# The order of three fp32r passes and their waits, and two reduction chains in three parts, in an attention and two-MLP kernel

## The chip, the cores and the metric

The kernel runs on one core of a Trainium2 chip. Its time is the device time of one execution in microseconds. TensorE is called PE, its weight loads PEld, VectorE DVE, ScalarE ACT, GpSimd POOL and SyncE SP, as in the profile.

## The reference

12,288 queries of 128 channels attend to 768 pooled keys, and the result goes through two MLPs of width 2,048:

```python
kv_pool = kv.reshape(B, H // r, r, W // r, r, C).mean(axis=(2, 4))     # r = 4: 768 keys
kv_flat = kv_pool.reshape(B, -1, C) @ w_sr
k = v = kv_flat
s = scale * (q @ k.transpose(0, 2, 1))
s = s - s.max(-1, keepdims=True)
a = np.exp(s)
a /= a.sum(-1, keepdims=True) + 1e-09
x = a @ v                                                  # (12288, 128)
h = x @ w_in;  y = (max(h, 0) + alpha * min(h, 0)) @ w_out     # first MLP
h = y @ w_in2; out = (h * sigmoid(1.702 * h)) @ w_out2         # second MLP
```

All data are float32.

## The kernel before

Everything is transposed: channels or features on the 128 partitions, tokens along the row. There are 24 tiles of 512 tokens. A product in full precision is three passes of fp32r matmuls, since each operand is split in a high part (a cast to fp32r) and a low part (the rest, made by a subtraction): high weights with the high operand (L713, in `up` L758), high weights with the low operand (L714, L761), low weights with the high operand (L715, L762). Each pass has a weight load of its own.

A tile is two MLP phases. In each, PE goes through 16 chunks of 128 features: `up(f)` makes a chunk of the hidden layer in one of the four banks of `ps_h`, ACT applies the function and makes `g_hi`, DVE makes `g_lo`, and three chunks later (`LAG`) `down(f)` adds the chunk into `ps_y1` or `ps_y2`. In the first MLP ACT makes `g_hi` directly (L436) and DVE `g_lo` (L606). In the second one ACT makes `g_full` (L440), the cast to `g_hi` is ACT's for odd chunks (L444) and DVE's for even ones (L614), and `g_lo` is DVE's (L616). Before `down(f)` PE waits for `g_split`, that is for `g_lo` of the chunk. The alpha of the first MLP is folded into the weights and a small product `mix`.

The attention of the next tile runs between these chunks, at places written out by hand. In the first MLP: ACT's exponentials of tile t+1 (`EXP_AT`), their low parts `a_lo` on DVE (L601), three of the six attention chunks on PE (`attend`, the other three after the last `down`), POOL's additions of the exponentials in `exp_sum`, and DVE's copy `q_hi` of new queries (L523, at chunk 6). In the second one: the six chunks of scores of the tile after (`SCORES_AT`), which ACT copies to SBUF and DVE reduces to `running_max` (L554), and two chains on DVE. `inverse_sums` (after chunk 6) brings `exp_sum` to one reciprocal per token, `token_max` (after chunk 11) brings `running_max` to one maximum per token. Both go through `over_squares`: a transpose in 32 x 32 squares, a reduction, three small copies; and then small operations, each waiting for the one before. Their rows go to DRAM and come back spread over all partitions on SP's queue, whose order is queries, sums, maxima, store of the output. POOL then subtracts the maximum from the six chunks of scores (L339), and ACT's exponentials wait for that. Between the MLPs DVE divides by the sums: `y_full` (L626), `y_hi` (L628), `y_lo` (L630).

PE, DVE, ACT and POOL each run the tile's program in order; tiles 1 to 21 are a loop.

Of the kernel before, what the change touches and what calls it, by code (L numbers as in the profile page):

```python
# [7 lines left out]
ALU = mybir.AluOpType  # L8
ACT = mybir.ActivationFunctionType
AX = mybir.AxisListType  # L10
# [7 lines left out]
RING = 4  # L18
A_RING = 4
KV_KEYS = 64  # L20
KV_RING = 4
DMA = 16
# [3 lines left out]
def attention_mlp_kernel(  # L26
# [15 lines left out]
    CH = FF // P  # L42
    KC = KEYS // P
    TILES = N // TOK
    UPS = 2 * CH
    SCALE = float(C) ** -0.5
    EPS = 1e-09
# [11 lines left out]
    QUERIES_AT = 6  # L59
    SCORES_AT = {2: 0, 4: 1, 5: 2, 7: 3, 8: 4, 10: 5}  # L60
    ATTENDED_AT = 4
    SUMS_AT = 6
    MAX_AT = 11
    FIRST_SUMS_AT = 9
    W2_HI_AT = {3: 0, 4: 1, 5: 2, 6: 3, 8: 4, 10: 5, 12: 6, 14: 7}
    CAST_ON_ACT = (1, 3, 5, 7, 9, 11, 13, 15)

    SQ = 32
    GROUPS = P // SQ
    STRIPS = TOK // SQ  # L70
# [3 lines left out]
    with ExitStack() as ctx:  # L74
# [9 lines left out]
        ps_h = psum("ps_h", [P, RING, 512])  # L84
        ps_x = psum("ps_x", [P, 512])
        ps_s = psum("ps_s", [P, 512])
        ps_y1 = psum("ps_y1", [P, 512])
        ps_y2 = psum("ps_y2", [P, 512])
# [7 lines left out]
        v_hi = sb("v_hi", [P, KC, C], F32R)  # L96
        v_lo = sb("v_lo", [P, KC, C], F32R)
        up_hi = [sb(f"up{m}_hi", [P, FF], F32R) for m in range(2)]
        up_lo = [sb(f"up{m}_lo", [P, FF], F32R) for m in range(2)]
        down_hi = [sb(f"down{m}_hi", [P, FF], F32R) for m in range(2)]  # L100
        down_lo = [sb(f"down{m}_lo", [P, FF], F32R) for m in range(2)]
# [16 lines left out]
        g_hi = sb("g_hi", [P, RING, TOK], F32R)  # L118
        g_lo = sb("g_lo", [P, RING, TOK], F32R)
# [104 lines left out]
        def cols(b):  # L224
            return slice(b * P, (b + 1) * P)
# [4 lines left out]
        def first(t):  # L230
            return isinstance(t, int) and t == 0
# [18 lines left out]
        def casts_before(f, on_act):  # L250
            return sum((j in CAST_ON_ACT) == on_act for j in range(f))
# [265 lines left out]
        def _(dve):  # L517
# [36 lines left out]
                nc.vector.tensor_tensor(running_max[:], s_sb[:, 0, :] if c == 1 else running_max[:], s_sb[:, c, :],  # L554
                                        ALU.max).then_inc(chunk_max_done, 1)

            def over_squares(src, parts, op, steps, before):


                nc.vector.transpose(squares, src[:]).then_inc(steps, 1)  # L560
                dve.wait_ge(steps, before + 1)
                nc.vector.tensor_reduce(parts[:, 0:STRIPS], squares.rearrange("p (c j) -> p c j", j=SQ), AX.X,  # L562
                                        op).then_inc(steps, 1)
                dve.wait_ge(steps, before + 2)
                for g in range(1, GROUPS):
                    nc.vector.tensor_copy(parts[0:SQ, g * STRIPS:(g + 1) * STRIPS],
                                          parts[g * SQ:(g + 1) * SQ, 0:STRIPS]).then_inc(steps, 1)
                dve.wait_ge(steps, before + GROUPS + 1)

            def token_max(b):  # L570

                before = b * STEPS
                dve.wait_ge(chunk_max_done, b * (KC - 1) + (KC - 1))
                over_squares(running_max, parts_max, ALU.max, max_steps, before)
                nc.vector.tensor_reduce(lines_max[:, 0:STRIPS], parts_max[0:SQ, :].rearrange("p (g c) -> p c g", g=GROUPS),
                                        AX.X, ALU.max).then_inc(max_steps, 1)
                dve.wait_ge(max_steps, before + STEPS)
                if not first(b):
                    dve.wait_ge(max_stored, b * DMA)
                nc.vector.transpose(row_max[:], lines_max[:]).then_inc(row_max_made, 1)  # L580

            def inverse_sums(u):
                before = u * STEPS
                dve.wait_ge(exp_sum_done, u * (KC - 1) + (KC - 1))
                over_squares(exp_sum, parts_sum, ALU.add, sum_steps, before)
                nc.vector.tensor_reduce(denom[:], parts_sum[0:SQ, :].rearrange("p (g c) -> p c g", g=GROUPS), AX.X,
                                        ALU.add).then_inc(sum_steps, 1)
                dve.wait_ge(sum_steps, before + STEPS)
                nc.vector.tensor_scalar(denom[:], denom[:], EPS, None, ALU.add).then_inc(denom_done, 1)
                dve.wait_ge(denom_done, u + 1)  # L590
                nc.vector.reciprocal(lines_inv[:, 0:STRIPS], denom[:]).then_inc(inv_done, 1)
                dve.wait_ge(inv_done, u + 1)
                if not first(u):
                    dve.wait_ge(inv_stored, u * DMA)
                nc.vector.transpose(row_inv[:], lines_inv[:]).then_inc(row_inv_made, 1)

            turned = ps_h[:, 2, :].rearrange("p (b k) -> p b k", b=BLOCKS)

# [33 lines left out]
            def tile(t, attend, score):  # L632
                for f in range(LAG, CH):
                    relu_lo(t, f)
                    if score and f == QUERIES_AT:
                        queries_hi(t + 1)
                    if first(t) and f == FIRST_SUMS_AT:
                        inverse_sums(0)
                    if attend and f in LO_AT:
                        weights_lo(t + 1, LO_AT[f])  # L640
                for c in range(len(LO_AT), KC if attend else 0):
                    weights_lo(t + 1, c)

                divide(t)
                for f in range(CH):
                    gelu_parts(t, f)
                    if attend and f == ATTENDED_AT:
                        attended_lo(t + 1)
                    if attend and f == SUMS_AT:
                        inverse_sums(t + 1)  # L650
                    if score and SCORES_AT.get(f, 0) >= 1:
                        chunk_max(t + 1, SCORES_AT[f])
                    if score and f == MAX_AT:
                        token_max(t + 1)
                if attend:
                    for f in range(LAG):
                        relu_lo(t + 1, f)
# [33 lines left out]
                        dve.wait_ge(scores0_out, KC)  # L691
                    nc.vector.tensor_tensor(s0(c), s0(c), ps_h[:, 3, :], ALU.subtract).then_inc(diff0_done, 1)
            dve.wait_ge(lines_cleared, 2)
            token_max(0)
            attended_lo(0)
            dve.wait_ge(mix_hi_made, 1)
            nc.vector.tensor_tensor(mix_lo[:], mix_ps, f32(mix_hi[:]), ALU.subtract).then_inc(mix_split, 1)
# [11 lines left out]

        @block.tensor  # L710
        def _(pe):
            def passes(out, w_hi_ap, w_lo_ap, m_hi_ap, m_lo_ap, start, stop):
                nc.tensor.matmul(out, w_hi_ap, m_hi_ap, start=start, stop=False)  # L713
                nc.tensor.matmul(out, w_hi_ap, m_lo_ap, start=False, stop=False)  # L714
                return nc.tensor.matmul(out, w_lo_ap, m_hi_ap, start=False, stop=stop)  # L715

            def keys_values(c):
                pe.wait_ge(pooled_made, (c + 1) * (P // KV_KEYS))
# [26 lines left out]
            def attend(u, c):  # L745
                if c == 0 and first(u):
                    pe.wait_ge(scores0_out, KC)
                pe.wait_ge(a_split, u * KC + (c + 1))
                passes(ps_x[:], v_hi[:, c, :], v_lo[:, c, :], a_hi[:, c % A_RING, :], a_lo[:, c % A_RING, :],
                       c == 0, c == KC - 1).then_inc(attended, 1)  # L750

            def up(t, m, f):
                src_hi, src_lo = ((x_hi, x_lo), (y_hi, y_lo))[m]
                if first(t) and f % (CH // PIECES) == 0:
                    pe.wait_ge((up0_lo_made, w2_lo)[m], f // (CH // PIECES) + 1)
                if f == 0:
                    pe.wait_ge((x_hi_made, y_hi_made)[m], t + 1)
                nc.tensor.matmul(ps_h[:, f % RING, :], up_hi[m][:, cols(f)], src_hi[:], start=True, stop=False)  # L758
                if f == 0:
                    pe.wait_ge((x_split, y_split)[m], t + 1)  # L760
                nc.tensor.matmul(ps_h[:, f % RING, :], up_hi[m][:, cols(f)], src_lo[:], start=False, stop=False)  # L761
                nc.tensor.matmul(ps_h[:, f % RING, :], up_lo[m][:, cols(f)], src_hi[:], start=False,  # L762
                                 stop=True).then_inc(up_done, 1)

            def down(t, m, f):
                if first(t) and f % (CH // PIECES) == 0:
                    pe.wait_ge((down0_lo_made, w2_lo)[m], f // (CH // PIECES) + 1 + m * PIECES)
                if f == 0 and m == 1 and not first(t):
                    pe.wait_ge(out_made, t)
                pe.wait_ge(g_split, t * UPS + (m * CH + f + 1))  # L770
                step = passes((ps_y1, ps_y2)[m][:], down_hi[m][:, cols(f)], down_lo[m][:, cols(f)],
                              g_hi[:, f % RING, :], g_lo[:, f % RING, :], f == 0, f == CH - 1)
                if f == CH - 1:
                    step.then_inc(y_complete, 1)

# [93 lines left out]
```

## Time and profile before

| | |
|---|---|
| median of 3 runs | 1328.65 us (1327.99 to 1331.34) |
| the profiled execution | 1329.05 us |
| its span, first to last instruction | 1327.2 us |
| PE busy | 1288.1 us, 97% |
| PEld busy | 1046.1 us, 79% |
| DVE busy | 992.1 us, 75% |
| ACT busy | 909.8 us, 69% |
| POOL busy | 409.5 us, 31% |

Matmuls overlap in the profile: one of 512 columns is shown as 0.39 us long while the next starts 0.23 us after it. A short wait of PE does not show as idle PE for that reason; it shows in the distance of the starts, and in the idle time before a weight load.

### The profile page before, as it was taken

The page shows a single profiled execution, that of the slowest core. Times are in us where ns is not written, and L with a number is a line of the kernel's source. Part 1 is how long each engine was busy: PE and PEld are TensorE (multiplying, and loading weights), DVE is VectorE, ACT ScalarE, POOL GpSimd, SP SyncE. Part 2 cuts the span into 40 slices and gives each one's busy share as a digit, 9 for nine tenths or more (in the row PEclk, how much of TensorE's full clock was granted, in tenths as well). Part 3 has the DMA queues.
Part 4 walks back from the last instruction along what each step waited for, and adds up shares of the span by engine and source line. Part 5 has one row for each costly group of instructions (what it writes and reads, how often), then busy time and mean ns, then how long its engine had stood idle before and what let it go on. Part 6 is the DMA issues. An engine that isn't in the chain of part 4 may idle for free.

```text
span 1327.2 us, 18973 instructions
## 1 busy us (share of the span) xinstructions
PE 1288.1 (97%) x5608; PEld 1046.1 (79%) x5608; DVE 992.1 (75%) x1759; ACT 909.8 (69%) x1570; POOL 409.5 (31%) x305
## 2 busy tenths in 40 slices
PE   5689999999999999999999999999999999999998
PEld 3478888888888888888888888888888888888886
DVE  6997867768678677687786776877867768778665
ACT  3567667776776667767766677677666776776665
POOL 1773142241331422413314224133042241340400
PEclk9799999999999999999999999999999999999999
DMA  8201000000010000000100000000001000000000
GB/s 283 100 17 32 9 24 24 14 26 20 12 32 8 24 24 16 24 24 8 32 8 24 26 14 24 24 8 32 9 22 29 10 24 24 8 24 12 13 16 8
DMA packets 17935, 36.81 MB, mean 28 GB/s; under 512 B 3456, under 2 KB 3584, under 8 KB 17280
## 3 DMA queue, kind: packets, MB, share of 16 engines
q1 hardware_dynamic: 17488, 33.47, 7.8%
q10 hardware_dynamic: 432, 3.15, 0.6%
q8 instruction: 8, 0.13, 0.0%
q14 instruction: 7, 0.06, 0.0%
HBM read 30.22 MB, written 6.39 MB: 28 GB/s over the span
## 4 chain that ended last, share of the span: by engine, by line
PE 86%; DVE 10%; ACT 3%; issue 1%; DMA 1%; SPq 0%; POOL 0%; DVEq 0%; ACTq 0%
PE ps_y L713 13%; PE ps_y L714 12%; PE ps_y L715 12%; PE ps_h L761 12%; PE ps_h L762 12%; PE ps_h L758 11%; PE ps_x L713 2%; DVE g_lo L616 2%; PE ps_x L715 2%; PE ps_x L714 2%; PE ps_s L713 2%; PE ps_s L715 2%; PE ps_s L714 2%; DVE parts_max L562 1%; DVE pooled L560 1%; ACT g_full L440 1%
## 5 line engine op out<-in xcount | busy, mean ns | idle before, releaser
L606 DVE SCALAR_TENSOR_TENSOR g_lo<-ps_h,g_hi 128x512 fp32r<-128x512 f32 x384 | 262.8, 690 | 207.3 <-ACT g_hi L436 204.8
L339 POOL TENSOR_TENSOR s_sb<-s_sb,max_sb 128x512 f32<-128x512 f32 x138 | 174.5, 1301 | 655.2 <-DMA max_sb<-max_row 655.2
L440 ACT ACTIVATE g_full<-ps_h 128x512 f32<-128x512 f32 x384 | 229.7, 599 | 192.5 <-PE ps_h L762 181.5
L436 ACT ACTIVATE g_hi<-ps_h 128x512 fp32r<-128x512 f32 x384 | 227.1, 596 | 157.6 <-PE ps_h L762 157.1
L713 PE MATMUL ps_y<-g_hi,down_hi 128*128 128x512 f32 x768 | 302.1, 393 | 6.1 <-DVE g_lo L606 2.9
L714 PE MATMUL ps_y<-g_lo,down_hi 128*128 128x512 f32 x768 | 299.2, 390 | 0.0
L715 PE MATMUL ps_y<-g_hi,down_lo 128*128 128x512 f32 x768 | 299.1, 389 | 0.0
L616 DVE TENSOR_TENSOR g_lo<-g_full,g_hi 128x512 fp32r<-128x512 f32 x384 | 260.0, 688 | 38.3 <-ACT g_hi L444 31.7
L713 PEld LDWEIGHTS ps_y<-g_hi,down_hi 128*128 128x128 f32 x768 | 144.1, 188 | 46.6 <-DVE g_lo L616 12.4
L353 POOL TENSOR_TENSOR exp_sum<-exp_sum,s_sb 128x512 f32<-128x512 f32 x92 | 140.2, 1524 | 91.9 <-ACT s_sb L426 91.4
L715 PEld LDWEIGHTS ps_y<-g_hi,down_lo 128*128 128x128 f32 x768 | 144.2, 188 | 30.4
L714 PEld LDWEIGHTS ps_y<-g_lo,down_hi 128*128 128x128 f32 x768 | 144.2, 188 | 28.9
L761 PE MATMUL ps_h<-y_lo,up_hi 128*128 128x512 f32 x384 | 151.3, 394 | 0.9 <-DVE y_lo L630 0.9
L758 PE MATMUL ps_h<-y_hi,up_hi 128*128 128x512 f32 x384 | 149.6, 390 | 1.2 <-DVE y_hi L628 1.2
L758 PE MATMUL ps_h<-x_hi,up_hi 128*128 128x512 f32 x384 | 149.7, 390 | 0.0
L762 PE MATMUL ps_h<-y_hi,up_lo 128*128 128x512 f32 x384 | 149.7, 390 | 0.0
L761 PE MATMUL ps_h<-x_lo,up_hi 128*128 128x512 f32 x384 | 149.6, 390 | 0.0
L762 PE MATMUL ps_h<-x_hi,up_lo 128*128 128x512 f32 x384 | 149.4, 389 | 0.0
L444 ACT CAST g_hi<-g_full 128x512 fp32r<-128x512 f32 x192 | 119.4, 622 | 6.1
L601 DVE TENSOR_TENSOR a_lo<-s_sb,a_hi 128x512 fp32r<-128x512 f32 x138 | 113.0, 819 | 10.6 <-ACT a_hi L432 10.6
L614 DVE CAST g_hi<-g_full 128x512 fp32r<-128x512 f32 x192 | 81.2, 423 | 37.3 <-ACT g_full L440 35.2
L432 ACT CAST a_hi<-s_sb 128x512 fp32r<-128x512 f32 x138 | 86.0, 623 | 4.4
(142 smaller groups left out, 1714.4 us busy)
## 6 DMA issues: line engine op xcount, KB each, us to landing
kv_raw<-kvT SPq DMA_DIRECT2D x12, 512.0 KB, 5.5
inv_sb<-inv_row SPq DMA_DIRECT2D x24, 256.0 KB, 3.0
outT<-out_sb SPq DMA_DIRECT2D x24, 256.0 KB, 2.0
q_raw<-qT SPq DMA_DIRECT2D x23, 256.0 KB, 2.7
max_sb<-max_row SPq DMA_DIRECT2D x23, 256.0 KB, 3.1
w_raw<-w_in SPq DMA_DIRECT2D x1, 1024.0 KB, 8.0
w_raw<-w_out SPq DMA_DIRECT2D x1, 1024.0 KB, 9.9
g_full<-w_in1T ACTq DMA_DIRECT2D x1, 1024.0 KB, 5.2
```

The source lines that it names most:

```text
L339: nc.gpsimd.tensor_tensor(s_sb[:, c, :], s_sb[:, c, :], max_sb[:], ALU.subtract).then_inc(diff_done, 1)
L353: nc.gpsimd.tensor_tensor(exp_sum[:], (scores_of(u, 0) if c == 1 else exp_sum[:]), scores_of(u, c), ALU.add).then_inc(exp_sum_done, 1)
L436: nc.scalar.activation(g_hi[:, f % RING, :], ps_h[:, f % RING, :], ACT.Relu).then_inc(act_done, 1)
L440: nc.scalar.activation(g_full[:, f % RING, :], ps_h[:, f % RING, :], ACT.Gelu_apprx_sigmoid).then_inc(act_done, 1)
L606: nc.vector.scalar_tensor_tensor(g_lo[:, f % RING, :], ps_h[:, f % RING, :], 0.0, f32(g_hi[:, f % RING, :]), ALU.max, ALU.subtract).then_i ...
L616: nc.vector.tensor_tensor(g_lo[:, f % RING, :], g_full[:, f % RING, :], f32(g_hi[:, f % RING, :]), ALU.subtract).then_inc(g_split, 1)
L713: nc.tensor.matmul(out, w_hi_ap, m_hi_ap, start=start, stop=False)
L714: nc.tensor.matmul(out, w_hi_ap, m_lo_ap, start=False, stop=False)
L715: return nc.tensor.matmul(out, w_lo_ap, m_hi_ap, start=False, stop=stop)
L758: nc.tensor.matmul(ps_h[:, f % RING, :], up_hi[m][:, cols(f)], src_hi[:], start=True, stop=False)
L761: nc.tensor.matmul(ps_h[:, f % RING, :], up_hi[m][:, cols(f)], src_lo[:], start=False, stop=False)
L762: nc.tensor.matmul(ps_h[:, f % RING, :], up_lo[m][:, cols(f)], src_hi[:], start=False, stop=True).then_inc(up_done, 1)
```

## The change

Three things. The three passes of every product are ordered high weights with high operand, low weights with high operand, high weights with low operand. In `down`, `attend` and `up(0)` the wait for the low part of the operand stands in front of the third pass alone, and `down` and `attend` get a wait for the high part in front of the first (`up(0)` has one already). And `inverse_sums` and `token_max` are cut in three parts (transpose; reduction; the rest), which stand after chunks 5, 6, 7 and after chunks 11, 12, 13 of the second MLP. `inverse_sums` is cut in the same way as `token_max`; where the chains run outside the second MLP, their three parts follow one another as before.

```diff
-    SUMS_AT = 6
-    MAX_AT = 11
+    SUMS_AT = (5, 6, 7)
+    MAX_AT = (11, 12, 13)
...
-            def over_squares(src, parts, op, steps, before):
-
-
-                nc.vector.transpose(squares, src[:]).then_inc(steps, 1)
-                dve.wait_ge(steps, before + 1)
-                nc.vector.tensor_reduce(parts[:, 0:STRIPS], squares.rearrange("p (c j) -> p c j", j=SQ), AX.X,
-                                        op).then_inc(steps, 1)
+
+
+            def over_groups(parts, steps, before):
                 dve.wait_ge(steps, before + 2)
                 for g in range(1, GROUPS):
                     nc.vector.tensor_copy(parts[0:SQ, g * STRIPS:(g + 1) * STRIPS],
                                           parts[g * SQ:(g + 1) * SQ, 0:STRIPS]).then_inc(steps, 1)
                 dve.wait_ge(steps, before + GROUPS + 1)
 
-            def token_max(b):
+            def token_max(b, part):
 
                 before = b * STEPS
-                dve.wait_ge(chunk_max_done, b * (KC - 1) + (KC - 1))
-                over_squares(running_max, parts_max, ALU.max, max_steps, before)
...
+                if part == 0:
+                    dve.wait_ge(chunk_max_done, b * (KC - 1) + (KC - 1))
+                    nc.vector.transpose(squares, running_max[:]).then_inc(max_steps, 1)
+                elif part == 1:
+                    dve.wait_ge(max_steps, before + 1)
+                    nc.vector.tensor_reduce(parts_max[:, 0:STRIPS], squares.rearrange("p (c j) -> p c j", j=SQ), AX.X,
+                                            ALU.max).then_inc(max_steps, 1)
+                else:
+                    over_groups(parts_max, max_steps, before)
...
+                    nc.vector.transpose(row_max[:], lines_max[:]).then_inc(row_max_made, 1)
...
-                    if attend and f == SUMS_AT:
-                        inverse_sums(t + 1)
+                    if attend and f in SUMS_AT:
+                        inverse_sums(t + 1, SUMS_AT.index(f))
                     if score and SCORES_AT.get(f, 0) >= 1:
                         chunk_max(t + 1, SCORES_AT[f])
-                    if score and f == MAX_AT:
-                        token_max(t + 1)
+                    if score and f in MAX_AT:
+                        token_max(t + 1, MAX_AT.index(f))
...
+            def passes_hi(out, w_hi_ap, w_lo_ap, m_hi_ap, start):
+                nc.tensor.matmul(out, w_hi_ap, m_hi_ap, start=start, stop=False)
+                nc.tensor.matmul(out, w_lo_ap, m_hi_ap, start=False, stop=False)
+
+            def pass_lo(out, w_hi_ap, m_lo_ap, stop):
+                return nc.tensor.matmul(out, w_hi_ap, m_lo_ap, start=False, stop=stop)
+
             def passes(out, w_hi_ap, w_lo_ap, m_hi_ap, m_lo_ap, start, stop):
-                nc.tensor.matmul(out, w_hi_ap, m_hi_ap, start=start, stop=False)
-                nc.tensor.matmul(out, w_hi_ap, m_lo_ap, start=False, stop=False)
-                return nc.tensor.matmul(out, w_lo_ap, m_hi_ap, start=False, stop=stop)
+                passes_hi(out, w_hi_ap, w_lo_ap, m_hi_ap, start)
+                return pass_lo(out, w_hi_ap, m_lo_ap, stop)
...
+                pe.wait_ge(a_hi_made, u * KC + (c + 1))
+                passes_hi(ps_x[:], v_hi[:, c, :], v_lo[:, c, :], a_hi[:, c % A_RING, :], c == 0)
                 pe.wait_ge(a_split, u * KC + (c + 1))
-                passes(ps_x[:], v_hi[:, c, :], v_lo[:, c, :], a_hi[:, c % A_RING, :], a_lo[:, c % A_RING, :],
-                       c == 0, c == KC - 1).then_inc(attended, 1)
+                pass_lo(ps_x[:], v_hi[:, c, :], a_lo[:, c % A_RING, :], c == KC - 1).then_inc(attended, 1)
...
-                nc.tensor.matmul(ps_h[:, f % RING, :], up_hi[m][:, cols(f)], src_hi[:], start=True, stop=False)
+                passes_hi(ps_h[:, f % RING, :], up_hi[m][:, cols(f)], up_lo[m][:, cols(f)], src_hi[:], True)
                 if f == 0:
                     pe.wait_ge((x_split, y_split)[m], t + 1)
-                nc.tensor.matmul(ps_h[:, f % RING, :], up_hi[m][:, cols(f)], src_lo[:], start=False, stop=False)
-                nc.tensor.matmul(ps_h[:, f % RING, :], up_lo[m][:, cols(f)], src_hi[:], start=False,
-                                 stop=True).then_inc(up_done, 1)
+                pass_lo(ps_h[:, f % RING, :], up_hi[m][:, cols(f)], src_lo[:], True).then_inc(up_done, 1)
...
+                if m == 0:
+                    pe.wait_ge(act_done, t * UPS + (f + 1))
+                elif f in CAST_ON_ACT:
+                    pe.wait_ge(act_cast, t * CASTS_ACT + (casts_before(f, True) + 1))
+                else:
+                    pe.wait_ge(dve_cast, t * CASTS_DVE + (casts_before(f, False) + 1))
+                passes_hi(out, down_hi[m][:, cols(f)], down_lo[m][:, cols(f)], g_hi[:, f % RING, :], f == 0)
                 pe.wait_ge(g_split, t * UPS + (m * CH + f + 1))
-                step = passes((ps_y1, ps_y2)[m][:], down_hi[m][:, cols(f)], down_lo[m][:, cols(f)],
-                              g_hi[:, f % RING, :], g_lo[:, f % RING, :], f == 0, f == CH - 1)
+                step = pass_lo(out, down_hi[m][:, cols(f)], g_lo[:, f % RING, :], f == CH - 1)
```

## Rows read from the trace of the kernel before

**Rows 1.** The page, part 2: granted TensorE clock in 40 slices, in tenths.
```profile
PEclk9799999999999999999999999999999999999999
```

**Rows 2.** One tile by windows: length, busy us (instructions) of each engine, clock, DMA.
```profile
590.01:643.01 53.00, 52.87 (x233) 43.12 (x231) 39.54 (x73) 37.39 (x65) 16.28 (x12) 1.00 0.07 20
```

**Rows 3.** Timeline, an undisturbed chunk: start us, us, engine, line, operation.
```profile
600.04 0.39 PE L758 MATMUL ps_h<-x_hi,up_hi 128*128 128x512 f32 x1
...
600.04 0.19 PEld L761 LDWEIGHTS ps_h<-x_lo,up_hi 128*128 128x128 f32 x1
...
600.49 0.39 PE L762 MATMUL ps_h<-x_hi,up_lo 128*128 128x512 f32 x1
...
600.72 0.39 PE L713 MATMUL ps_y<-g_hi,down_hi 128*128 128x512 f32 x1
...
601.40 0.39 PE L758 MATMUL ps_h<-x_hi,up_hi 128*128 128x512 f32 x1
```

**Rows 4.** Waits of the weight loads: us in total, times, longest us.
```profile
PEld ps_y L713 <- DVE g_lo L616: 12.4, 23, 0.6
...
PEld ps_h L761 <- DVE y_lo L630: 6.4, 23, 1.1
...
PEld ps_s L713 <- ACT s_sb L419: 4.6, 22, 0.2
```

**Rows 5.** Timeline, the end of the second MLP: DVE, then PE.
```profile
639.03 0.70 DVE L560 STREAM_TRANSPOSE pooled<-running_max 128x512 f32<-128x512 f32 x1
...
641.50 0.39 DVE L614 CAST g_hi<-g_full 128x512 fp32r<-128x512 f32 x1
...
641.92 1.29 DVE L616 TENSOR_TENSOR g_lo<-g_full,g_hi 128x512 fp32r<-128x512 f32 x2
...
642.15 0.39 PE L762 MATMUL ps_h<-y_hi,up_lo 128*128 128x512 f32 x1
...
642.67 0.50 PE L713 MATMUL ps_y<-g_hi,down_hi 128*128 128x512 f32 x1
...
644.87 0.40 PE L758 MATMUL ps_h<-x_hi,up_hi 128*128 128x512 f32 x1
```

**Rows 6.** Timeline, the start of the second MLP, PE.
```profile
619.08 0.39 PE L758 MATMUL ps_h<-y_hi,up_hi 128*128 128x512 f32 x1
...
619.27 0.19 PEld L761 LDWEIGHTS ps_h<-y_lo,up_hi 128*128 128x128 f32 x1 [0.22 <-DVE y_lo L630]
...
619.61 0.40 PE L762 MATMUL ps_h<-y_hi,up_lo 128*128 128x512 f32 x1
```

**Rows 7.** Timeline, PE: waits in the first and the last tile.
```profile
53.75 0.50 PE L713 MATMUL ps_x<-a_hi,v_hi 128*128 128x512 f32 x1 [0.32 <-DVE a_lo L601]
...
54.55 3.74 PE L824 MATMUL ps_y<-down_full,g_full 128*128 128x128 f32 x32
...
78.17 0.50 PE L713 MATMUL ps_y<-g_hi,down_hi 128*128 128x512 f32 x1 [2.86 <-DVE g_lo L606]
...
88.89 0.50 PE L761 MATMUL ps_h<-y_lo,up_hi 128*128 128x512 f32 x1 [0.68 <-DVE y_lo L630]
...
92.58 0.47 PE L713 MATMUL ps_y<-g_hi,down_hi 128*128 128x512 f32 x1 [0.21 <-DVE g_lo L616]
...
1323.23 0.50 PE L713 MATMUL ps_y<-g_hi,down_hi 128*128 128x512 f32 x1
```

**Rows 8.** Timeline: subtractions of the maximum (POOL), first exponential (ACT).
```profile
646.30 7.54 POOL L339 TENSOR_TENSOR s_sb<-s_sb,max_sb 128x512 f32<-128x512 f32 x6 [29.90 <-DMA max_sb<-max_row]
...
654.41 0.62 ACT L426 ACTIVATE s_sb<-s_sb 128x512 f32<-128x512 f32 x1
```

**Rows 9.** The copies of the queries: ns min/median/max, first and last start.
```profile
L523 DVE CAST q_hi<-q_raw x23: 417/417/1520, 14.7 to 1183.8; 128x512 fp32r<-128x512 f32 x23
```

**Rows 10.** The page, part 5: busy us, mean ns, idle before.
```profile
L606 DVE SCALAR_TENSOR_TENSOR g_lo<-ps_h,g_hi 128x512 fp32r<-128x512 f32 x384 | 262.8, 690 | 207.3 <-ACT g_hi L436 204.8
...
L436 ACT ACTIVATE g_hi<-ps_h 128x512 fp32r<-128x512 f32 x384 | 227.1, 596 | 157.6 <-PE ps_h L762 157.1
```

More of the change, by code:

```diff
@@ L568, in over_squares @@
                 dve.wait_ge(steps, before + GROUPS + 1)
-            def token_max(b):
+            def token_max(b, part):
                 before = b * STEPS
-                dve.wait_ge(chunk_max_done, b * (KC - 1) + (KC - 1))
-                over_squares(running_max, parts_max, ALU.max, max_steps, before)
[L575 to L580, printed above, removed]
@@ L582, in inverse_sums @@
-            def inverse_sums(u):
-                before = u * STEPS
[L584 to L595, printed above, removed]
+                if part == 0:
[7 more added lines that the diff above has]
+                    over_groups(parts_max, max_steps, before)
+                    nc.vector.tensor_reduce(lines_max[:, 0:STRIPS],
+                                            parts_max[0:SQ, :].rearrange("p (g c) -> p c g", g=GROUPS), AX.X,
+                                            ALU.max).then_inc(max_steps, 1)
+                    dve.wait_ge(max_steps, before + STEPS)
+                    if not first(b):
+                        dve.wait_ge(max_stored, b * DMA)
+                    nc.vector.transpose(row_max[:], lines_max[:]).then_inc(row_max_made, 1)
@@ new lines, in inverse_sums @@
+            def inverse_sums(u, part):
+                before = u * STEPS
+                if part == 0:
+                    dve.wait_ge(exp_sum_done, u * (KC - 1) + (KC - 1))
+                    nc.vector.transpose(squares, exp_sum[:]).then_inc(sum_steps, 1)
+                elif part == 1:
+                    dve.wait_ge(sum_steps, before + 1)
+                    nc.vector.tensor_reduce(parts_sum[:, 0:STRIPS], squares.rearrange("p (c j) -> p c j", j=SQ), AX.X,
+                                            ALU.add).then_inc(sum_steps, 1)
+                else:
+                    over_groups(parts_sum, sum_steps, before)
+                    nc.vector.tensor_reduce(denom[:], parts_sum[0:SQ, :].rearrange("p (g c) -> p c g", g=GROUPS), AX.X,
+                                            ALU.add).then_inc(sum_steps, 1)
+                    dve.wait_ge(sum_steps, before + STEPS)
+                    nc.vector.tensor_scalar(denom[:], denom[:], EPS, None, ALU.add).then_inc(denom_done, 1)
+                    dve.wait_ge(denom_done, u + 1)
+                    nc.vector.reciprocal(lines_inv[:, 0:STRIPS], denom[:]).then_inc(inv_done, 1)
+                    dve.wait_ge(inv_done, u + 1)
+                    if not first(u):
+                        dve.wait_ge(inv_stored, u * DMA)
+                    nc.vector.transpose(row_inv[:], lines_inv[:]).then_inc(row_inv_made, 1)
@@ L637, in tile @@
                     if first(t) and f == FIRST_SUMS_AT:
-                        inverse_sums(0)
+                        for part in range(3):
+                            inverse_sums(0, part)
                     if attend and f in LO_AT:
@@ L693, in _ @@
             dve.wait_ge(lines_cleared, 2)
-            token_max(0)
+            for part in range(3):
+                token_max(0, part)
             attended_lo(0)
@@ L769, in down @@
                     pe.wait_ge(out_made, t)
+                out = (ps_y1, ps_y2)[m][:]
+                if m == 0:
+                    pe.wait_ge(act_done, t * UPS + (f + 1))
+                elif f in CAST_ON_ACT:
+                    pe.wait_ge(act_cast, t * CASTS_ACT + (casts_before(f, True) + 1))
+                else:
+                    pe.wait_ge(dve_cast, t * CASTS_DVE + (casts_before(f, False) + 1))
+                passes_hi(out, down_hi[m][:, cols(f)], down_lo[m][:, cols(f)], g_hi[:, f % RING, :], f == 0)
                 pe.wait_ge(g_split, t * UPS + (m * CH + f + 1))
-                step = passes((ps_y1, ps_y2)[m][:], down_hi[m][:, cols(f)], down_lo[m][:, cols(f)],
-                              g_hi[:, f % RING, :], g_lo[:, f % RING, :], f == 0, f == CH - 1)
+                step = pass_lo(out, down_hi[m][:, cols(f)], g_lo[:, f % RING, :], f == CH - 1)
                 if f == CH - 1:
```

## The prediction

> **What bounds the kernel now.** I read the head of the page first [rows 1]. The granted clock is full in every slice but the first two, so from there on a microsecond of TensorE work costs the same everywhere; one tile in the middle [rows 2] has PE busy 52.87 of its 53.00 us and nobody else above 44. The page warns that a busy PE is not PE at its peak, so I went to the timeline. In an undisturbed chunk [rows 3] six matmuls of 512 columns (three passes of `up`, three of `down`) go from 600.04 to 601.40: 1.36 us, 0.2267 us each, and each weight load starts with the matmul ahead of it and runs under it. A steady tile issues 96 + 96 passes of `up` and `down`, 3 of `mix`, 18 of attention and 18 of scores: 231, and 231 x 0.2267 = 52.36 us. The tile takes 53.00 [rows 2], so **only 0.64 us of a tile is waiting**. Nothing in the change removes a matmul. What it can give is therefore inside that 0.64, times some 22 tiles, plus the start and the tail.
>
> The list of waits of the weight loads [rows 4] names what they are: the first pass of `down` for `g_lo` (23 times), the second pass of the second `up` for `y_lo` (23 times), and the scores for ACT's copy (22 times). That is one of each in a tile.
>
> **Wait A, end of the second MLP.** [rows 5] DVE ends `g_lo` of chunk 11 and starts the maxima chain at 639.03; the next chunk's cast starts at 641.50, so the chain holds DVE 2.47 us. Only then come the cast and `g_lo` of chunk 12, which starts at 641.92. PE has begun its last pass of `up` at 642.15 and its `down` of chunk 12 would follow at 642.38, but starts at 642.67; the next matmuls are stretched too. From 642.15 to 644.87 lie ten intervals: 2.72 us against 2.27. A costs 0.45 us.
>
> The change hits A twice. First, the wait for `g_lo` now stands in front of the third pass only, two intervals (0.45 us) later, and the first two need `g_hi` alone. Second, the chain is cut: after chunk 11 only the transpose (0.70) is in the way. By hand, from the same rows: transpose from 639.03 to about 639.76; cast and subtraction of chunk 12, 0.42 + 0.69, done by about 640.9; the reduction (I take 0.7, like the transpose), then `g_lo` of 13 by 642.3; the rest of the chain, 2.47 - 0.73 - 0.73 = 1.0, then the cast and `g_lo` of 14 by 644.3, and of 15 by 644.9. PE without A needs them at 642.6, 643.9, 645.3 and 646.7 (two intervals into each `down`, chunks of 1.36 us apart). The nearest one has 1.0 us to spare. Either half alone would nearly do; A goes wholly: 22 tiles x 0.45 = **9.9 us**. Bounds: nothing is regained, 0; all, 9.9.
>
> **Wait B, start of the second MLP.** [rows 6] The load for the pass with `y_lo` waits until 619.27, where the pass ahead began at 619.08; the one after it starts at 619.61, 0.08 late, and 0.02 more are lost in the next passes. Now two passes with `y_hi` go first (to 619.53), and `y_lo` is there at 619.27. 21 tiles x 0.09 = **1.9 us** (bounds 0 and 2.1).
>
> **Start and tail.** [rows 7] holds four single waits with the time before the changed place. In tile 0's attention PE waits for the last `a_lo` and then does three passes; now one pass is left after it. That is two intervals, 0.45, and 32 small matmuls stand behind it on PE, so they end earlier too. At 78.17 PE has waited 2.86 for a `g_lo` that DVE makes after the first sums chain: two passes move ahead of it, 0.45. At 88.89 the wait for `y_lo`: one pass moves ahead of it, 0.23. At 92.58 the wait for `g_lo` of chunk 0: PE is idle for 0.21 after a matmul that is shown 0.39 long, so the three passes begin 0.38 late; I take 0.3 back. Sum 1.4. In the last two tiles, where no scores or attention cover DVE, there are five of the kind, the last of which is the row at 1323.23, after which the last `down` follows; they cost 0.17 to 0.31 each, **1.1 us** together. The start is 1.4, bounds -2.3 (3.7 lost to the clock, rival 2) and 1.5.
>
> **What I cost at nothing.** The order of the passes: each load takes 0.19 us and there is one for each matmul, also for the second pass, which uses the weights of the first again [rows 3]. So high, high, low had no cheap reload to lose. The added waits (32 for `down` and 6 for attention in a tile): the wait that `down` has now lies between 600.49 and 600.72, inside those 1.36 us, and costs no time that I can see when it is already satisfied; the bound above is 0.01 us each, one step of the timeline's last digit. 38 x 24 x 0.01 = 9 us, a rival below. The sums in three parts start a chunk earlier; `exp_sum` is ready in the first MLP, since its last exponential is issued before it ends. The maxima end about 1.7 us later (two chunks of casts and subtractions pass in between). Queued behind them: SP stores and loads the maximum, then its output store, for which it has 5 us; POOL's six subtractions, which now end at about 655.5 instead of 653.84 [rows 8]. The first exponential is issued at 654.41, the first subtraction done at 647.6: 6.8 us of cover, and the later ones have more. Without that cover each microsecond late would hold ACT, then `g_hi`, then PE. The scores' wait stays: 0.64 - 0.45 - 0.09 is about 0.1.
>
> **Sum**: 9.9 + 1.9 + 1.4 + 1.1 = 14.3 us. The profiled execution took 1329.05 us, 0.4 over the median, so 1329.05 - 14.3 = 1314.8, and **1314.5 us** on the median's footing.
>
> **Rivals.** (1) *Only part of A goes.* DVE does the same work, and one of the `g_lo` of chunks 13 to 15 might be the new late one, because its small copies take longer apart than together. My margins are 1.0 us and more. If half of A stays: 1314.5 + 5 = 1319.5.
>
> (2) *Slow clock for longer at the start.* PE's work in the first attention becomes two passes, a pause and one pass. The 32 small matmuls behind it take 3.7 us [rows 7] at the full clock; if the rise comes after them they take up to twice that: +3.7, 1318.
>
> (3) *The added waits are not free*: 9 us back, 1323.5; at 0.015 each there is no change left, 1328.
>
> (4) *Slower: DVE and POOL collide over `q_hi`.* [rows 8, 9] DVE copies the queries at chunk 6 of the first MLP, at about the moment at which POOL's subtractions end now. They will end some 1.7 us later, so the copy falls under them. The row of the copies has a median of 0.417 us and one of 1.520, in tile 0, where POOL works at that moment. So the copy may take 1.1 us more in every tile, and `g_lo` of chunks 6 and 7 comes late. What speaks against it is slack: `g_lo` is needed three chunks, 4.08 us, after its `up`, and takes 0.39 (end of the matmul) + 0.60 + 0.69 [rows 3, 10], which leaves 2.4; DVE also waits 207.3 us for ACT over 384 `g_lo`, 0.54 each, so it catches up in two or three chunks. It decides from a backlog of 2.4 us on, and makes the kernel slower from 3.0 on. Three operations stretched by 1.1 each make 3.3: 0.9 lost in 22 tiles, 20 us, against 14 gained: 1334.
>
> The Trainium skill (SBUF — State Buffer, section "SBUF: two separate sides") says that GpSimd and a VectorE operation in a two-port mode hold a shared port pair as an exclusive lock, and that the loser blocks for the whole instruction. The 1.520 row agrees with that. By that rule the copy would wait for at most one subtraction under way, about 1.3 us, which is still inside the slack.
>
> **Chances.** The forecast (both waits gone, 1312 to 1317.5) 0.70; rival 1 0.10; rival 2 0.05; rival 3 0.09, of which 0.06 lands within 0.3%; rival 4 0.06, of which 0.01 within. 0.3%, 4 us here, is about what a measurement of this kernel can tell from no change. Faster: 0.70 + 0.10 + 0.05 + 0.03 = 0.88, of which I move 0.03 to no change for what I have not seen: 0.85 faster, 0.10 same, 0.05 slower. The range runs from 1311 (the scores' wait goes too, 22 x 0.1, and the bounds of the start) to 1323 (rivals 1 and 2 and the light form of 3), which leaves out less than 2 in 10.
>
> **What would show it.** In a window of one tile the period should be 52.4 to 52.5 us with 231 loads. The waits of `g_lo` and `y_lo` should leave the list of PE's waits but for the start; the passes around the 642 us place should be 0.227 apart, with the maxima's transposes, reduction and copies separated by casts and subtractions. POOL's subtractions should start 1.5 to 1.8 us later in the tile, and the copy of the queries should be longer than 0.417 in the median, with no wait of PE behind it. The prediction is wrong if chunks without a stall take more than 1.36 us (rival 3), if PE waits for `g_lo` in the first MLP (rival 4), or if a new wait stands at the end of the second one (rival 1).

## The result, and the profile after

The changed kernel takes **1316.11 us** (median of 4 executions, 1314.76 to 1316.63) against 1329.99 us of the kernel before, run beside it on the same chip (4 executions, 1327.99 to 1331.89). The ratio is **0.9894, interval 0.9875 to 0.9913**: 13.9 us less by the medians and 14.1 by the ratio, where the prediction said 14.3. The profiled execution took 1314.76 us. One later execution of the kernel before, 1823.49 us at a mean granted clock of 0.67, is left out of every ratio below.

The page after; its clock row is word for word the one of [rows 1]:
```profile
span 1313.0 us, 19141 instructions
...
PE 1278.4 (97%) x5608; PEld 1050.0 (80%) x5608; DVE 996.1 (76%) x1759; ACT 909.0 (69%) x1570; POOL 413.0 (31%) x305
```

The span is 14.2 us shorter. One tile after by windows, to be read against [rows 2]:
```profile
625.21:677.65 52.44, 52.44 (x233) 43.29 (x231) 40.04 (x73) 37.35 (x65) 16.45 (x12) 1.00 0.07 20
```

The same 231 loads take 52.44 us and no longer 53.00; 0.08 us of waiting are left over the 52.36 of pure passes. The waits of the weight loads after, against [rows 4]:
```profile
PEld ps_s L726 <- ACT s_sb L419: 4.6, 22, 0.2
PEld ps_y L730 <- DVE g_lo L617: 3.2, 1, 3.2
PEld ps_h L730 <- DVE y_lo L641: 1.7, 2, 1.3
```

`g_lo` of the second MLP, 23 times before, is gone (the one left, L617, is the start's), and `y_lo` fell from 23 times to 2. The scores' wait stands as it was: 22 times, and it is those 0.08 us of a tile. Timeline, the end of the second MLP after, DVE and then PE, against [rows 5]:
```profile
632.54 0.70 DVE L571 STREAM_TRANSPOSE pooled<-running_max 128x512 f32<-128x512 f32 x1
633.16 0.38 DVE L625 CAST g_hi<-g_full 128x512 fp32r<-128x512 f32 x1
633.58 0.69 DVE L627 TENSOR_TENSOR g_lo<-g_full,g_hi 128x512 fp32r<-128x512 f32 x1
634.19 0.68 DVE L574 TENSOR_REDUCE parts_max<-pooled 128x16 f32<-128x512 f32 x1
634.79 0.68 DVE L627 TENSOR_TENSOR g_lo<-g_full,g_hi 128x512 fp32r<-128x512 f32 x1
635.50 0.56 DVE L562 COPY parts_max<-parts_max 32x16 f32<-32x16 f32 x3
...
636.51 0.39 DVE L625 CAST g_hi<-g_full 128x512 fp32r<-128x512 f32 x1
636.94 1.30 DVE L627 TENSOR_TENSOR g_lo<-g_full,g_hi 128x512 fp32r<-128x512 f32 x2
...
635.88 0.39 PE L726 MATMUL ps_y<-g_hi,down_hi 128*128 128x512 f32 x1
636.11 0.39 PE L727 MATMUL ps_y<-g_hi,down_lo 128*128 128x512 f32 x1
636.34 0.39 PE L730 MATMUL ps_y<-g_lo,down_hi 128*128 128x512 f32 x1
```

The chain is cut as written. The cast and the subtraction of chunk 12 come right behind the transpose, and `g_lo` of 12 is there at 634.27 where the third pass of its `down` starts at 636.34. The passes are 0.22 to 0.23 us apart all along. The start, after, against [rows 7]:
```profile
53.54 0.50 PE L730 MATMUL ps_x<-a_lo,v_hi 128*128 128x512 f32 x1 [0.43 <-DVE a_lo L612]
53.88 3.73 PE L849 MATMUL ps_y<-down_full,g_full 128*128 128x128 f32 x32
...
77.88 0.50 PE L730 MATMUL ps_y<-g_lo,down_hi 128*128 128x512 f32 x1 [2.77 <-DVE g_lo L617]
...
88.57 0.50 PE L730 MATMUL ps_h<-y_lo,up_hi 128*128 128x512 f32 x1 [0.86 <-DVE y_lo L641]
```

### The profile page after: what moved, and what is told of

It is laid out like the page before. It is cut to its first block, busy times and chain, and to the rows that moved or that the text cites. A ratio compares the mean times of both kernels' runs of the same rounds, so it can differ in the third digit from the quotient of the medians.

```text
span 1313.0 us, 19141 instructions
## 1 busy us (share of the span) xinstructions
PE 1278.4 (97%) x5608; PEld 1050.0 (80%) x5608; DVE 996.1 (76%) x1759; ACT 909.0 (69%) x1570; POOL 413.0 (31%) x305
## 4 chain that ended last, share of the span: by engine, by line
PE 95%; DVE 3%; DMA 1%; ACT 0%; issue 0%; SPq 0%; POOL 0%; DVEq 0%; ACTq 0%
PE ps_y L726 14%; PE ps_y L730 14%; PE ps_y L727 14%; PE ps_h L730 13%; PE ps_h L726 13%; PE ps_h L727 13%; PE ps_s L726 2%; PE ps_x L730 2%; PE ps_x L726 2%; PE ps_x L727 2%; PE ps_s L730 2%; PE ps_s L727 2%; DVE a_lo L612 1%; DMA kv_raw<-kvT 1%; DVE pooled L674 0%
## 5 line engine op out<-in xcount | busy, mean ns | idle before, releaser
L617 DVE SCALAR_TENSOR_TENSOR g_lo<-ps_h,g_hi 128x512 fp32r<-128x512 f32 x384 | 262.4, 689 | 189.9 <-ACT g_hi L436 184.7
L339 POOL TENSOR_TENSOR s_sb<-s_sb,max_sb 128x512 f32<-128x512 f32 x138 | 178.3, 1329 | 685.5 <-DMA max_sb<-max_row 685.5
L726 PE MATMUL ps_y<-g_hi,down_hi 128*128 128x512 f32 x768 | 298.9, 389 | 0.0
L627 DVE TENSOR_TENSOR g_lo<-g_full,g_hi 128x512 fp32r<-128x512 f32 x384 | 263.8, 693 | 45.0 <-ACT g_hi L444 38.3
L612 DVE TENSOR_TENSOR a_lo<-s_sb,a_hi 128x512 fp32r<-128x512 f32 x138 | 116.6, 845 | 10.6 <-ACT a_hi L432 10.6
```

What stands on the lines that cost most here:

```text
L339: nc.gpsimd.tensor_tensor(s_sb[:, c, :], s_sb[:, c, :], max_sb[:], ALU.subtract).then_inc(diff_done, 1)
L612: nc.vector.tensor_tensor(a_lo[:, c % A_RING, :], scores_of(u, c), f32(a_hi[:, c % A_RING, :]), ALU.subtract).then_inc(a_split, 1)
L617: nc.vector.scalar_tensor_tensor(g_lo[:, f % RING, :], ps_h[:, f % RING, :], 0.0, f32(g_hi[:, f % RING, :]), ALU.max, ALU.subtract).then_i ...
L627: nc.vector.tensor_tensor(g_lo[:, f % RING, :], g_full[:, f % RING, :], f32(g_hi[:, f % RING, :]), ALU.subtract).then_inc(g_split, 1)
```

## The experiments

All ratios are to the kernel before, run beside each experiment on the same chip. Three chips were used; the medians of the kernel before on them are 1330.17, 1331.15 and 1330.20 us, so differences of 1 to 2 us between two experiments say little by themselves, and the traces decide.

**Half one: passes and waits alone.** PE's block of the kernel after, DVE's chains of the kernel before.

```diff
 # kernel before, with:
-    def passes(...)            # one wait for the low part ahead of three passes
+    def passes_hi(...)         # wait for high, two passes
+    def pass_lo(...)           # wait for low, one pass (up(0), down, attend)
```

> The new order of passes with its split waits, and both reduction chains whole as before. My theory (the gain is the time that PE no longer waits in front of a first pass; the chains in parts hardly matter once the waits are split): g_lo of chunk 12 was there at 642.66 and the third pass would want it at 642.60, so some 0.06 to 0.2 us of wait A stay in each of 22 tiles, 1.3 to 4 us: 1317.5 to 1320, tile period 52.5 to 52.6 us. Rival (the shorter chain makes the gain, the waits only serve the second MLP's start): wait A stays at 0.45, so 1316 + 9.9 = 1326, tile period 52.9.

Measured: 1316.37 us, ratio 0.9894 (0.9876 to 0.9911), the result of the whole change. DVE's chain and the `g_lo` behind it, then PE:
```profile
633.98 0.70 DVE L560 STREAM_TRANSPOSE pooled<-running_max 128x512 f32<-128x512 f32 x1
...
636.46 0.39 DVE L614 CAST g_hi<-g_full 128x512 fp32r<-128x512 f32 x1
636.88 1.29 DVE L616 TENSOR_TENSOR g_lo<-g_full,g_hi 128x512 fp32r<-128x512 f32 x2
...
637.33 0.39 PE L713 MATMUL ps_y<-g_hi,down_hi 128*128 128x512 f32 x1
...
637.78 0.39 PE L717 MATMUL ps_y<-g_lo,down_hi 128*128 128x512 f32 x1
```
```profile
637.63 0.19 PEld L717 LDWEIGHTS ps_y<-g_lo,down_hi 128*128 128x128 f32 x1
```

The chain holds DVE for 2.48 us as before. The first of the two `g_lo` ends at about 637.57, too late for a first pass at 637.33 and just in time for a third at 637.78. There is next to nothing to spare: the weight load of the third pass starts at 637.63, 0.07 later than the pass ahead of it (637.56), with which it would start if nothing held it, and a steady tile takes 52.46 us on average over 21 tiles against 52.44. The expectation let 0.06 to 0.2 us of wait A stay; 0.02 did.

**Half two: the chains alone.** The kernel after with PE's block of the kernel before.

```diff
-    SUMS_AT = 6;  MAX_AT = 11
+    SUMS_AT = (5, 6, 7);  MAX_AT = (11, 12, 13)
 # PE unchanged
```

> The chains in three parts alone, passes and waits as before. My theory: g_lo of chunk 12 is done before 641, so wait A goes wholly without split waits (9.9 us), wait B and those of start and tail stay (about 4 us): 1330 - 10 = 1320, tile period 52.5 to 52.6, with the wait for y_lo still in the list 20 times or more. Rival (a g_lo of chunks 13 to 15 becomes the late one when PE asks 0.45 us earlier): half of A stays, 1325, period 52.8.

Measured: 1321.07 us, ratio 0.9926 (0.9906 to 0.9945). One tile, and the waits:
```profile
559.88:612.41 52.53, 52.53 (x232) 43.21 (x231) 39.54 (x72) 37.36 (x65) 16.45 (x12) 1.00 0.06 20
```
```profile
PEld ps_h L774 <- DVE y_lo L641: 6.7, 23, 1.4
...
PEld ps_y L726 <- DVE g_lo L617: 4.4, 3, 3.5
```

This is as expected. Wait A is gone by this half too (53.00 less 52.53 is 0.47), and B stands with its 0.09: the two halves overlap in A, and only the split wait takes B.

**The order without the split.** New order of passes, but every wait in front of the first, chains whole. It tells whether the order itself is worth anything.

```diff
 # kernel before, with:
     pe.wait_ge(low part made)
-    high·high, high·low operand, low weights
+    high·high, low weights, high·low operand
```

> Only the order of the three passes changed; every wait (high and low part) stands in front of the first pass, also in the up of chunk 0, and the chains are whole. My theory: each pass has a weight load of its own in either order, 0.2267 us apart, so order alone is worth nothing: 1330 within 2, or up to 0.23 us a tile slower (5 us, 1335) because the up of chunk 0 now waits for the low part before its first pass. Rival (the order itself makes matmuls or loads faster): the undisturbed chunk takes under 1.36 us and the kernel comes out at 1316 to 1325.

Measured: 1336.85 us (10 executions), ratio **1.0051 (1.0037 to 1.0065)**, slower, and by more than expected. The waits, and the start of the second MLP, against [rows 4, 6]:
```profile
PEld ps_y L713 <- DVE g_lo L616: 12.5, 23, 0.6
PEld ps_h L713 <- DVE y_lo L630: 12.3, 23, 2.4
```
```profile
569.23 0.39 PE L717 MATMUL ps_x<-a_lo,v_hi 128*128 128x512 f32 x1
569.64 0.50 PE L713 MATMUL ps_h<-y_hi,up_hi 128*128 128x512 f32 x1
569.98 0.40 PE L714 MATMUL ps_h<-y_hi,up_lo 128*128 128x512 f32 x1
```

A is untouched. The kernel before had split `up(0)`'s wait already; here the first pass waits for `y_lo` as well and starts 0.18 late, the next 0.11 and the third 0.01: 0.30 a tile where [rows 6] lost 0.09. The rest of the tile is as before: the 21 tiles take 53.21 us each on average against 52.99, which is just this difference. So the order gives nothing by itself; its worth is that the low operand comes last. The loss of the 21 tiles is 4.5 us of the 6.7 between the medians. In the profiled execution 1.5 more lie ahead of them, where 7 passes of tile 0 run at the lower clock level (last section), and five of the ten executions have a mean granted clock of 0.990 and take 1337.6 to 1339.9 us, against 1333.2 to 1335.6 of the four with 0.994; that part is not the order's price.

**The split in `up` alone.** It prices B by itself.

```diff
 # kernel before, with:
     def up(t, m, f):
-        high·high; wait low; high·low operand; low weights
+        high·high; low weights; wait low; high·low operand
```

> The kernel before with the new order and the split wait in up alone (the second wait stood apart there before, ahead of the second pass; now it is ahead of the third); down, attention and the chains are those of before. My theory: wait B goes, 0.1 us in 21 tiles, and 0.23 in each of the first and the last tile: 2.5 us, 1330 - 2.5 = 1327.5, tile period 52.9. Rival (B is only passed on to the first down of the second MLP): no change, period 53.0.

Measured: 1327.74 us (9 executions), ratio 0.9978 (0.9968 to 0.9988), as expected. The wait for `y_lo` leaves the steady tiles, `g_lo` stays at 12.4 us in 23:
```profile
563.33:616.19 52.86, 52.73 (x232) 43.20 (x231) 39.56 (x72) 37.35 (x65) 16.30 (x12) 1.00 0.07 20
```

B is worth 0.13 to 0.14 a tile this way, and 0.09 (52.53 less 52.44) once A is gone.

**More waits.** 34 further waits a tile, each already satisfied, between first and second pass: as near as one gets to doubling rival 3's suspect.

```diff
     def passes_hi(...):
         nc.tensor.matmul(out, w_hi_ap, m_hi_ap, ...)
+        pe.wait_ge(*high)      # again; up(0) and all of down
         nc.tensor.matmul(out, w_lo_ap, m_hi_ap, ...)
```

> The changed kernel with one more wait, already satisfied, in front of the second pass of every down and of up 0: 34 more waits a tile, 816 in all. My theory (a satisfied wait is free on PE): 1316 within 1.5, tile period 52.44. Rival (each costs about 0.01 us, so that the changed kernel already paid 9 us for its own): 8 us more, 1324, tile period 52.8.

Measured: 1316.61 us, ratio 0.9895 (0.9877 to 0.9913); a steady tile takes 52.45 us on average against 52.44. 816 waits cost at most 0.01 us a tile. Rival 3 falls.

**The queries' copy out of POOL's way.** It tells what rival 4's collision costs.

```diff
-    QUERIES_AT = 6
+    QUERIES_AT = 9
```

> The changed kernel with DVE's copy of the queries after chunk 9 of the first MLP instead of chunk 6, when POOL has done its subtractions. My theory: the copy is 0.417 us again in the median instead of 0.868, and the time stays at 1316 within 1.5, since DVE had the slack. Rival (the collision of DVE and POOL costs time in the changed kernel): 0.45 us a tile come back, up to 10 us, 1306.

The rows on it of the kernel after, against [rows 8, 9], and the same group of this run:
```profile
641.29 7.74 POOL L339 TENSOR_TENSOR s_sb<-s_sb,max_sb 128x512 f32<-128x512 f32 x6 [31.29 <-DMA max_sb<-max_row]
...
647.46 0.62 ACT L426 ACTIVATE s_sb<-s_sb 128x512 f32<-128x512 f32 x1
...
L523 DVE CAST q_hi<-q_raw x23: 415/868/1136, 14.5 to 1171.2; 128x512 fp32r<-128x512 f32 x23
```
```profile
L523 DVE CAST q_hi<-q_raw x23: 414/416/917, 14.5 to 1179.6; 128x512 fp32r<-128x512 f32 x23
```

Measured: 1317.89 us, ratio 0.9901 (0.9884 to 0.9918), and a steady tile of 52.44 us on average. So the collision is real (a median of 868 ns against 416) and costs a steady tile nothing. The kernel isn't better for its removal. Its median is 1.8 us higher, a little more than the expectation allowed; by the intervals of the two ratios the two kernels can't be told apart. In the profiled executions, 4.15 us apart, all of the difference lies ahead of the `mix` passes of tile 1 (140.12 us here, 135.97 in the kernel after; the next 21 tiles take 1101.23 us in both), and it is another mechanism. In tile 0 the queries' copy now stands in front of the sums chain (at 70.43, 0.92 us), and the chain ends later:
```profile
72.72 3.54 DVE L562 COPY parts_sum<-parts_sum 32x16 f32<-32x16 f32 x3
...
78.62 0.79 PE L730 MATMUL ps_y<-g_lo,down_hi 128*128 128x512 f32 x1 [3.60 <-DVE g_lo L617]
```
```profile
78.60:85.00 6.40, 6.38 (x15) 5.01 (x16) 6.40 (x8) 1.10 (x2) 3.58 (x4) 0.51 0.36 85
```

PE waited 3.60 us at 78.62 and then ran at a granted clock of 0.51, the 1.2 GHz level, with passes 0.43 us apart, until about 84.8.

**How much backlog it takes.** Rival 4 said that 2.4 us of backlog decide. Three idle copies ahead of `q_hi` in tiles 1 to 21, and then six (three of them into a second tile, hence two lines).

```diff
                 if not isinstance(b, int):
+                    for i in range(3):       # the second run: 6
+                        nc.vector.tensor_copy(first_s[2 + i][:], q_raw[:])
                 nc.vector.tensor_copy(q_hi[:], q_raw[:]).then_inc(q_hi_made, 1)
```

> The changed kernel with three more copies of the queries into unused tiles ahead of the real one, in tiles 1 to 21: DVE is held at chunk 6 of the first MLP for 3 more copies of 0.42 to 1.1 us. My theory: g_lo of the next chunks is late by 1.3 to 3.3 us (with POOL in the way nearer to the upper end), against a slack of 2.4 us: a stall of 0 to 0.9 us a tile, so 1316 to 1334, and if there is one it is PE's third pass of down that waits for g_lo of the first MLP. Rival (the slack is much smaller than 2.4 us, so the collision was close to costing time): 1.5 us or more a tile, over 1345.

> As e8, with six more copies of the queries instead of three. In e8 three copies took 2.5 us, most of it until POOL was done, and g_lo of chunk 7 came 2.3 us late without a stall. Three further copies come after POOL and should take 0.33 us each, so that g_lo of chunk 7 is 3.3 us late. My theory (the slack of a g_lo of the first MLP is 2.4 us): a stall of about 0.9 us in each of 21 tiles, tile period 53.3, 1316 + 19 = 1335 (1328 to 1342), and PE's third pass of down waits for g_lo of the first MLP. Rival (DVE's idle time in the next chunks pays for it, the slack is over 3.3): 1316, period 52.44.

Three copies: 1315.95 us, ratio 0.9889 (0.9872 to 0.9905). Six: 1323.88 us, 0.9953 (0.9938 to 0.9968). Timeline of three:
```profile
646.55 0.69 DVE L620 SCALAR_TENSOR_TENSOR g_lo<-ps_h,g_hi 128x512 fp32r<-128x512 f32 x1 [0.67 <-ACT g_hi L436]
647.16 2.56 DVE L525 COPY first_s<-q_raw 128x512 f32<-128x512 f32 x3
...
649.97 1.27 DVE L620 SCALAR_TENSOR_TENSOR g_lo<-ps_h,g_hi 128x512 fp32r<-128x512 f32 x2
```

and of six, with the waits of its weight loads behind it:
```profile
650.60 0.69 DVE L620 SCALAR_TENSOR_TENSOR g_lo<-ps_h,g_hi 128x512 fp32r<-128x512 f32 x1 [0.67 <-ACT g_hi L436]
651.21 2.54 DVE L525 COPY first_s<-q_raw 128x512 f32<-128x512 f32 x3
653.66 1.09 DVE L525 COPY w_raw<-q_raw 128x512 f32<-128x512 f32 x3
...
655.01 1.28 DVE L620 SCALAR_TENSOR_TENSOR g_lo<-ps_h,g_hi 128x512 fp32r<-128x512 f32 x2
...
655.74 0.50 PE L733 MATMUL ps_y<-g_lo,down_hi 128*128 128x512 f32 x1
```
```profile
PEld ps_y L733 <- DVE g_lo L620: 12.5, 22, 3.0
```

`g_lo` would start a chunk of 1.36 us after the one before. It starts 2.06 us late (649.97 less 647.91) without a wait of PE, and 3.05 us late (655.01 less 651.96) with a third pass 0.08 late (655.74, where 655.66 was its turn). In one tile of the run with three copies they took 3.61 us, `g_lo` came 3.12 late and the third pass 0.14. So the limit is 3.0 us of backlog, not 2.4. With six copies the 21 tiles take 52.77 us each on average, 0.33 more than in the kernel after, or 7 us in all. The expectation of 0.9 a tile and 1335 us was wrong, because it reckoned with a slack of 2.4; its rival, a slack of over 3.3, was wrong too.

**Further than the change.** The scores' wait is the last one in a tile, so their six places were spread; in the next run tile 0's sums chain was cut too and moved ahead.

```diff
-    SCORES_AT = {2: 0, 4: 1, 5: 2, 7: 3, 8: 4, 10: 5}
+    SCORES_AT = {0: 0, 2: 1, 4: 2, 6: 3, 8: 4, 10: 5}
 # the second run also:
-    FIRST_SUMS_AT = 9
+    FIRST_SUMS_AT = (4, 5, 7)          # a part of inverse_sums(0) at each
```

> The changed kernel with the six chunks of scores at chunks 0, 2, 4, 6, 8, 10 of the second MLP instead of 2, 4, 5, 7, 8, 10. The wait that is left in a steady tile is PE's for ACT's copy of scores 3, which stands behind ACT's cast of chunk 7, before scores 4. My theory: evenly spread, no scores follow within one chunk, that wait goes, 0.08 us in 22 tiles: 1314.5, tile period 52.36. Rival (PE, ACT or DVE have a new late place, at chunk 0 above all, where ACT starts the phase): 1317 or more, with a new wait in the list.

> e7 with the first sums chain (tile 0) in three parts after chunks 4, 5 and 7 of the first MLP instead of in one piece after chunk 9, where PE then waits 2.8 us for g_lo of chunk 10. My theory: two thirds of the chain's 6 us are its small operations waiting for POOL, and they stay in one piece, but two chunks' idle time of DVE and the 1.4 us of the first two parts are gained: the stall falls by 1 to 1.5 us, 1313, tile period 52.36 as in e7. Rival (POOL is at its subtractions there and holds every small operation as long or longer): the stall only moves to g_lo of chunk 8, 1314 or more. Executions of one kernel differ by 1 to 2 us, so the trace of tile 0 decides rather than the time.

Even scores: 1314.18 us, ratio 0.9872 (0.9856 to 0.9889). With the first sums: **1311.57 us, ratio 0.9865 (0.9849 to 0.9882)**, the lowest median of all, though the intervals of the two ratios overlap almost wholly. One tile of the former, and the wait of the latter in tile 0:
```profile
556.34:608.70 52.36, 52.36 (x232) 43.37 (x231) 39.53 (x72) 37.57 (x65) 16.45 (x12) 1.00 0.06 20
```
```profile
73.43 0.51 PE L729 MATMUL ps_y<-g_lo,down_hi 128*128 128x512 f32 x1 [1.94 <-DVE g_lo L617]
```

The tile is at 52.36, the 231 passes with nothing between them, as the prediction worked out from [rows 3]. In the other run PE's wait in tile 0 moved to an earlier chunk and is 1.94 us, against 2.56 in the run with the even scores alone: 0.6 less, not the expected 1 to 1.5. The profiled execution reaches `mix` of tile 1 3.1 us earlier (134.40 against 137.46); some 1.4 of that are 7 passes at the lower clock level in the other execution, which this one doesn't have.

## Why the prediction was right

Three stretches of the two traces, cut at the starts of the `mix` passes, give the account:

| stretch | before | after | gain | predicted |
|---|---|---|---|---|
| start to `mix` of tile 1 | 137.46 | 135.97 | 1.49 | 1.4 + one A = 1.85 |
| from there, 21 tiles | 1112.86 | 1101.23 | 11.63 | 21 x 0.54 = 11.3 |
| the last two tiles | 73.48 | 72.32 | 1.16 | 1.1 |

**Waits A and B.** Right in place, cause and size: 0.55 us a tile against 0.54. "Either half alone would nearly do" holds: the cut chains alone remove A, and the split waits alone leave 0.02 of it. A backlog needs removing once, so the gains of the halves (by the medians 1330.17 less 1316.37 = 13.8 us for the waits, 1330.17 less 1321.07 = 9.1 for the chains) don't add. What the chains' cut adds to the split wait is hardly time but margin, of which the first experiment has none left. In the kernel after the tightest `g_lo` of this place is that of chunk 14, there at 637.63 for a third pass at 639.06. Up to the weight load of that pass, at 638.83, these are 1.2 us, where the prediction, which counted to the same point, had 1.0.

**Start.** The term was 1.4 and measures 1.04 (1.49 less one A of 0.45). The step that was mis-sized is the sum of its four waits, which took each as if it stood alone. The first attention gave more than the 0.45: the first `up` starts 0.68 earlier (57.37 against 58.05). But the wait at 77.88 ends when DVE is done, and DVE was only 0.29 earlier; most of the 0.68 went into a longer wait there. The moved passes then gave their 0.45, and `mix` of tile 0 starts 0.74 earlier. Likewise `y_lo` comes when DVE has it, 0.32 earlier, whatever PE gained ahead.

**What was costed at nothing.** The added waits are free, shown by nearly doubling them. The order is worth nothing by itself, shown by the third experiment. POOL's subtractions start 28.61 us after the second MLP's first pass (at 612.68) against 27.22 before, 1.4 later where 1.5 to 1.8 was said. From the end of the first subtraction (641.29 + 1.29) to the first exponential (647.46) it is now 4.9 us, so the cover held.

**Rival 4** was right as a mechanism and didn't decide: one copy is stretched by 0.45 us in the median, not three operations by 1.1. The `g_lo` of the first MLP aren't stretched at all: in the kernel after they take 0.69 us on average, as before, and none of the 384 takes longer than 0.693, those beside the subtractions included. Rival 4's number of 2.4 us was wrong as well. The three chunks, 4.08 us, lead from the last pass of an `up` to the last pass of the `up` ahead of the `down` in question. The third pass of that `down`, which wants `g_lo` now, starts three intervals later, 0.68 us; 2.4 + 0.68 = 3.1, against the 3.0 measured. Two of the three come from the split wait, which the prediction had counted for wait A and forgot here. The Trainium skill (SBUF — State Buffer, section "SBUF: two separate sides") says that of a two-port operation of VectorE and an operation of GpSimd the one that starts first keeps the shared port pair for its whole instruction, while the other blocks. The 868 ns agree with it: they lie between the 416 of an undisturbed copy and that plus a 1.29 us subtraction, as for a copy that waits for what is left of a subtraction under way.

**Rival 1** did not occur. **Rival 2** asked the right question at the wrong place, as the last section shows; the first slices of the clock row are unchanged.

## What to carry to other kernels

Where a matmul is made of several passes, put the operand that is ready last into the last pass, and give it a wait of its own: satisfied waits are free, and each pass that moves ahead is slack, here 0.45 us for two. The new order without the split wait, and with the wait of `up(0)` moved to its first pass, was a loss. And count the slack of every consumer anew once a wait has moved, and the gains ahead of a wait that another engine ends as zero until that engine is earlier too.

## What the runs showed of the hardware

**A slow restart.** Behind a pass whose weight load had to wait, the next pass starts 0.33 to 0.34 us later and not 0.23 (77.88 to 78.21 here, 569.64 to 569.98 in the third experiment). There a pass that starts 0.18 late costs 0.30 in all.

**Some kinds of DVE's operations are stretched beside POOL, others aren't.** Copies of 32 x 16 take 0.19 us each in a steady tile (0.56 for three, above) and 1.18 each in tile 0 of the run with the late queries (3.54 for three), where POOL is busy throughout. The operations behind them in the same chain:
```profile
76.30 0.25 DVE L597 TENSOR_REDUCE denom<-parts_sum 32x16 f32<-32x64 f32 x1
76.58 0.90 DVE L600 TENSOR_SCALAR denom<-denom 32x16 f32<-32x16 f32 x1
77.52 0.24 DVE L602 RECIPROCAL lines_inv<-denom 32x16 f32<-32x16 f32 x1
77.79 0.20 DVE L606 STREAM_TRANSPOSE row_inv<-lines_inv 32x32 f32<-32x32 f32 x1
```

The TENSOR_SCALAR is stretched (its median over all tiles is 0.16 us), while the reduction, the reciprocal and the transpose take what they take elsewhere. The added time is up to 1 us for an operation of 0.2, so small ones lose most in proportion.

**The clock falls behind a long wait in tile 0.** After PE's wait at 77 to 79 us eight of the twelve profiled executions run 5 to 13 passes 0.43 apart, the others none. The windows behind that wait, 0.51 in the run with the late queries (above), and in the kernel after:
```profile
77.90:84.00 6.10, 6.10 (x27) 5.01 (x28) 6.10 (x9) 3.21 (x6) 6.10 (x5) 1.00 0.32 89
```

The wait had been 3.60 us there and 2.77 here, but its length alone does not decide: five of the other profiled executions show 7 such passes after waits of 2.38 to 2.84 us, and the kernel before shows none after 2.86. Each costs 0.2 us, so they cost some 1 to 3 us together, which is the size of what separates executions of one kernel: in 31 of the kernel before, those with a mean granted clock of 0.991 took 1330.7 to 1332.3 us, those with 0.993 and 0.994 took 1328.1 to 1330.5, and three with 0.992 lie between 1329.6 and 1331.9. In the version with the first sums cut, whose wait is 1.94 us, no such pass is seen, and its four executions lie within 0.9 us. That the shorter wait is what keeps the clock up is argued from one profile, not shown; what decides it in the other executions stays open.
